# Scaling attention probabilities on GpSimd before their transposes, instead of scaling the output

## What was changed

The factor is now computed for each unit (`unit_scale`), and GpSimd multiplies the unit's probabilities by it in place (`prob_scale`) before TensorE transposes them. `zb`, its copy and the multiplication of the output are gone, and the output is split straight from PSUM. The probabilities have three buffers instead of two. On GpSimd the weight pieces are interleaved with the units. The gates of the first batch are computed ahead of the first unit.

```diff
-        pr = [main(f"pr{r}", [P, UC * P]) for r in range(2)]
+        PR = 3
+        pr = [main(f"pr{r}", [P, UC * P]) for r in range(PR)]
...
-        AHEAD = [v0[5], fill[0].pop(0)]
-        order += [("att", 0), ("att", 1)] + AHEAD
+        AHEAD, fill[0] = fill[0], []
+        order += [("att", 0), ("att", 1)] + AHEAD + [("att", 2)]
         for u_ in range(NU + 3):
             if u_ < NU:
                 order += [("prT", u_, 0), ("prT", u_, 1)]
-                if u_ + 2 < NU:
+                if 0 < u_ < NU - 2:
                     order.append(("att", u_ + 2))
                 order += fill[u_]
...
-                order += [("zb", u_ // 2 - 1), ("pv", u_ // 2 - 1)]
+                order.append(("pv", u_ // 2 - 1))
...
-            for j in range(N_FIRST, NPIECE):
+            def prob_scale(u_):
+
+                pool.wait_ge(pscale_ok, u_ + 1)
+                for k_, i, c0 in unit_tiles(u_):
+                    cols = slice(c0, c0 + (i + 1) * P)
+                    nc.gpsimd.tensor_scalar(pr[u_ % PR][:, cols], pr[u_ % PR][:, cols], pscale[:, u_, k_:k_ + 1], None,
+                                            ALU.mult).then_inc(scaled_ok, 1)
+
+            prob_scale(0)
+            for u_ in range(NU - 1):
+                prob_scale(u_ + 1)
+                for j in piece_at.get(u_, []):
+                    piece_lo(j)
+            for j in range(piece_at[NU - 1][0], NPIECE):
                 piece_lo(j)
...
+            def unit_scale(u_):
+
+                after_read(dve, ("att", u_))
+                _, p, _, e = units[u_]
+                nc.vector.tensor_scalar(pscale[:, u_, :], rowsum[:, u_, :], 1e-9, None, ALU.add).then_inc(pstep, 1)
+                dve.wait_ge(pstep, 2 * u_ + 1)
+                nc.vector.reciprocal(pscale[:, u_, :], pscale[:, u_, :]).then_inc(pstep, 1)
+                dve.wait_ge(pstep, 2 * u_ + 2)
+                nc.vector.tensor_tensor(pscale[:, u_, :], pscale[:, u_, :], gate[:, tile_slice(u_ // 2), 2 * p + e],
+                                        ALU.mult).then_inc(pscale_ok, 1)
...
+            gates_rank(0)
             softmax_max(0)
             softmax_max(1)
-            gates_rank(0)
+            gates_norm(0)
+            unit_scale(0)
+            softmax_max(2)
             for u_ in range(NU + 3):
...
-                if u_ % 2 == 1 and u_ < NU:
-                    prob_scale(u_ // 2)
                 if u_ < NU:
                     prT_evac(u_)
                 if u_ % 2 == 1 and 3 <= u_ < NU - 1:
                     y_lo((u_ - 3) // 2)
-                if u_ + 2 < NU:
+                if 0 < u_ < NU - 2:
                     softmax_max(u_ + 2)
+                if u_ + 1 < NU:
+                    unit_scale(u_ + 1)
...
-                if u_ % 2 == 0 and 2 <= u_ <= NU:
-                    y_scale(u_ // 2 - 1)
...
                     _, u_, g = key
-                    if g == 0:
-                        after_read(pe, ("att", u_))
+                    pe.wait_ge(scaled_ok, 2 * u_ + 1 + g)
                     ps = claim(key)
```

More of the change, by code:

```diff
@@ L94, in mlstm_moe_mixer @@
         rowsum = sb("rowsum", [P, NU, 2])
-        pscale = sb("pscale", [P, NW, 2, 2])
-        pwide = [sb(f"pwide{r}", [P, 2, 2, EH]) for r in range(2)]
+        pscale = sb("pscale", [P, NU, 2])
         class Region:
@@ L179, in mlstm_moe_mixer @@
         UC = CHUNKS + 1
-        pr = [main(f"pr{r}", [P, UC * P]) for r in range(2)]
+        PR = 3
+        pr = [main(f"pr{r}", [P, UC * P]) for r in range(PR)]
         RT = 3
         prT = [main(f"prT{r}", [P, UC, P]) for r in range(RT)]
-        zb = [main(f"zb{r}", [P, 2, P]) for r in range(2)]
-        yf = [main(f"yf{r}", [P, 2, P]) for r in range(2)]
         y_last = [[main(f"y_{nm}{r}", [P, 2, P], F32R) for nm in ("hi", "lo")] for r in range(2)]
@@ L290, in mlstm_moe_mixer @@
                (v0[1], "S1"), (("back", L), "B6"), (v0[2], "B4"), (k1, "B5"), (q0, "S0"), (q1, "S1"), (("xT", L), "B7"),
-               (v0[3], "B4"), (v0[4], "B6")]
+               (v0[3], "B4"), (v0[4], "B6"), (v0[5], "B5")]
         order += [key for key, _ in end]
@@ L395, in mlstm_moe_mixer @@
                 take(key, ("B4", "B5", "B6", "B7", "S0", "S1"))
-            elif kind in ("vproj", "qkproj", "prT", "zb", "pv", "x2", "tok1", "ch1"):
+            elif kind in ("vproj", "qkproj", "prT", "pv", "x2", "tok1", "ch1"):
                 take(key, ("B4", "B5", "B6", "B7"))
@@ L461, in mlstm_moe_mixer @@
         pscale_ok = sem("pscale_ok")
+        scaled_ok = sem("scaled_ok")
         fin_ok = sem("fin_ok")
@@ L471, in mlstm_moe_mixer @@
         k_twice = sem("k_twice")
-        y_lo_ok = sem("y_lo_ok")
         x2_hi_ok = sem("x2_hi_ok")
@@ L863, in _ @@
             v_evac(v0[4])
+            v_evac(v0[5])
             def gate_exp(b):
@@ L872, in softmax_exp @@
                 act.wait_ge(max_ok, u_ + 1)
-                if u_ >= 2:
-                    after_pe(act, ("prT", u_ - 2, 1))
+                if u_ >= PR:
+                    after_pe(act, ("prT", u_ - PR, 1))
                 for k_, i, c0 in unit_tiles(u_):
                     cols = slice(c0, c0 + (i + 1) * P)
-                    last = nc.scalar.activation(pr[u_ % 2][:, cols], ps[:, cols], ACT.Exp,
+                    last = nc.scalar.activation(pr[u_ % PR][:, cols], ps[:, cols], ACT.Exp,
                                                 bias=negmax[:, u_, k_:k_ + 1], accum_out=rowsum[:, u_, k_:k_ + 1])
@@ L887, in prT_evac @@
                                      ACT.Copy).then_inc(free(key), 1)
[L889 to L894, removed]
             def y_hi(w):
-                after_read(act, ("pv", w))
+                ps = wait_filled(act, ("pv", w))
                 if x2_after(w) and x2_after(w - 2):
                     after_pe(act, ("x2", x2_after(w - 2)[-1]))
-                nc.scalar.activation(y_parts(w)[0], yf[w % 2][:, :, :], ACT.Copy).then_inc(y_hi_ok, 1)
+                nc.scalar.activation(y_parts(w)[0], ps[:, 0:2 * P].rearrange("p (a t) -> p a t", t=P), ACT.Copy)\
+                    .then_inc(y_hi_ok, 1)
             def x2_hi(n):
@@ L912, in _ @@
             after_read(act, ("xT", NT - 1))
+            gate_exp(0)
             softmax_exp(0)
-            v_evac(v0[5])
             for u_ in range(NU + 3):
@@ L920, in _ @@
                 if u_ == 0:
-                    gate_exp(0)
+                    for key in AHEAD:
+                        qk_hi(key)
                 if u_ < NU:
                     prT_evac(u_)
-                    for key in (AHEAD[1:] if u_ == 0 else []) + fill[u_]:
+                    for key in fill[u_]:
                         (qk_hi if key[0] == "qkproj" else v_evac)(key)
@@ L932, in _ @@
                         x2_hi(n)
-                if u_ % 2 == 0 and 2 <= u_ <= NU:
-                    zb_evac(u_ // 2 - 1)
                 if u_ in (NU - 2, NU):
@@ L1246, in prT_evac @@
                                       ps[:, 0:4 * P].rearrange("p (a t) -> p a t", t=P)).then_inc(free(key), 1)
[L1248 to L1266, removed]
@@ L1268, in y_scale @@
-            def y_scale(w):
-                ps = wait_filled(dve, ("pv", w))
[L1271 to L1278, removed]
+            def unit_scale(u_):
[7 more added lines that the diff above has]
+                                        ALU.mult).then_inc(pscale_ok, 1)
@@ L1279, in y_lo @@
+            def y_lo(w):
+                ps = wait_filled(dve, ("pv", w))
                 dve.wait_ge(y_hi_ok, w + 1)
                 hi, lo = y_parts(w)
-                rest(lo, yf[w % 2][:, :, :], hi, y_lo_ok)
+                rest(lo, ps[:, 0:2 * P].rearrange("p (a t) -> p a t", t=P), hi, free(("pv", w)))
             x2_count = [0]
@@ L1302, in residual @@
                 nc.vector.tensor_tensor(u[:, n, :], ps[:, 0:D], as_f32(x2[0][:, n, :]), ALU.add).then_inc(free(key), 1)
+            gates_rank(0)
             softmax_max(0)
             softmax_max(1)
-            gates_rank(0)
+            gates_norm(0)
+            unit_scale(0)
+            softmax_max(2)
             for u_ in range(NU + 3):
-                if u_ - 1 in GATES_AT:
+                if u_ - 1 in GATES_AT[1:]:
                     gates_norm(GATES_AT.index(u_ - 1))
-                if u_ % 2 == 1 and u_ < NU:
-                    prob_scale(u_ // 2)
                 if u_ < NU:
@@ L1315, in _ @@
                     y_lo((u_ - 3) // 2)
-                if u_ + 2 < NU:
+                if 0 < u_ < NU - 2:
                     softmax_max(u_ + 2)
-                for key in (AHEAD[1:] if u_ == 0 else []) + fill.get(u_, []):
+                if u_ + 1 < NU:
+                    unit_scale(u_ + 1)
+                for key in (AHEAD if u_ == 0 else []) + fill.get(u_, []):
                     if key[0] == "qkproj":
@@ L1577, in step @@
                     for j in range(lo, hi):
-                        last = nc.tensor.transpose(ps[:, (j - lo) * P:(j - lo + 1) * P], pr[u_ % 2][:, j * P:(j + 1) * P],
```

(4 more changed lines are left out.)

## The program it belongs to

```python
for e in range(E):
    q = x @ wq[e]
    k = x @ wk[e]
    v = x @ wv[e]
    scores = scale * (q @ k.transpose(0, 2, 1))
    scores = np.where(causal, -1000000000.0, scores)
    scores = scores - scores.max(-1, keepdims=True)
    a = np.exp(scores)
    a /= a.sum(-1, keepdims=True) + 1e-09
    ye = a @ v @ wo[e]
    for kk in range(K):
        mask = topk[:, :, kk] == e
        out += mask[..., None] * w[:, :, kk:kk + 1] * ye
```

## Baseline

| | value |
|---|---|
| median of three runs | 353.63 us |
| profiled execution, its own time | 353.65 us |
| its span in the profile | 351.9 us |
| TensorE matmul (PE) busy | 342.8 us, 97% |
| TensorE weight load (PEld) busy | 302.3 us, 86% |
| VectorE (DVE) busy | 195.1 us, 55% |
| ScalarE (ACT) busy | 164.8 us, 47% |
| GpSimd (POOL) busy | 64.3 us, 18% |
| chain that ended last, share of TensorE | 88% |

### Its profile

One profiled execution on the slowest core, in us unless ns is written; L12 is line 12 of the kernel. 1 busy time (PEld: TensorE's weight loads), 2 busy tenths in 40 slices (PEclk: granted clock), 3 DMA queues, 4 the chain that ended last, 5 costly groups with the idle time before them and its releaser, 6 DMA issues.

```text
span 351.9 us, 7529 instructions
## 1 busy us (share of the span) xinstructions
PE 342.8 (97%) x2908; PEld 302.3 (86%) x2908; DVE 195.1 (55%) x450; ACT 164.8 (47%) x378; POOL 64.3 (18%) x82
## 2 busy tenths in 40 slices
PE   7999999999899999999999999999999999999996
PEld 3788888899789889888889998898989899998985
DVE  6888988867895886887964446221214112141212
ACT  5476767555687776666674366321112121211110
POOL 4266354122012222000014435110000000000000
PEclk9999999999999999999999999999999999999999
DMA  5968545200131430140002414100002000020002
GB/s 146 273 221 256 167 120 147 62 0 2 40 96 46 93 91 2 22 112 4 2 2 81 131 45 115 35 3 0 0 2 75 2 0 0 2 75 2 0 0 75
DMA packets 12290, 22.38 MB, mean 64 GB/s; under 512 B 1472, under 2 KB 8640, under 8 KB 12256
## 3 DMA queue, kind: packets, MB, share of 16 engines
q1 hardware_dynamic: 12256, 21.92, 21.6%
HBM read 17.59 MB, written 1.97 MB: 56 GB/s over the span
## 4 chain that ended last, share of the span: by engine, by line
PE 88%; DVE 4%; ACT 2%; issue 2%; DMA 1%; SPq 1%; POOL 0%; DVEq 0%; POOLq 0%; ACTq 0%
PE psS L1673 18%; PE psB L1382 17%; PE psBcell L1382 15%; PE psS L1382 8%; PE psS L1409 4%; PE psBcell L1435 3%; PE psBcell L1595 3%; PE psBcell L1578 3%; PE psB L1595 2%; PE psB L1578 2%; PE psBcell L1427 2%; PE psS L1471 2%; PE psS L1478 2%; PE psS L1473 1%; PE psB L1447 1%
## 5 line engine op out<-in xcount | busy, mean ns | idle before, releaser
L1673 PE MATMUL psS<-w_ch_hi,rT_lo 128*128 128x320 f32 x144 | 44.5, 309 | 0.0
L1673 PE MATMUL psS<-w_ch_lo,rT_hi 128*128 128x320 f32 x144 | 44.4, 309 | 0.0
L1673 PE MATMUL psS<-w_ch_hi,rT_hi 128*128 128x320 f32 x144 | 44.3, 308 | 0.0
L1369 DVE SCALAR_TENSOR_TENSOR rT_lo<-psB,rT_hi 128x512 fp32r<-128x512 f32 x18 | 12.5, 692 | 51.4 <-ACT rT_hi L978 51.4
L1369 DVE SCALAR_TENSOR_TENSOR rT_lo<-psBcell,rT_hi 128x512 fp32r<-128x512 f32 x18 | 12.5, 692 | 45.4 <-ACT rT_hi L978 45.4
L978 ACT ACTIVATE rT_hi<-psB 128x512 fp32r<-128x512 f32 x18 | 10.8, 599 | 52.1 <-PE psB L1382 52.1
L877 ACT ACTIVATE pr<-psS,negmax 128x768 f32<-128x768 f32 (+5 forms) x48 | 30.1, 638 | 9.9 <-issue 5.0
L978 ACT ACTIVATE rT_hi<-psBcell 128x512 fp32r<-128x512 f32 x18 | 10.8, 599 | 49.7 <-PE psBcell L1382 49.7
L636 POOL TENSOR_TENSOR w_ch_lo<-raw,w_ch_hi 128x640 fp32r<-128x640 f32 (+1 forms) x10 | 16.8, 1678 | 72.7 <-ACT w_ch_hi L728 72.6
L1382 PE MATMUL psS<-ks,qs 128*128 128x512 f32 (+3 forms) x128 | 29.2, 353 | 0.4 <-DVE qs L1150 0.4
L1236 DVE TENSOR_REDUCE negmax<-psS 128x1 f32<-128x768 f32 (+5 forms) x48 | 27.6, 616 | 2.5 <-PE psS L1568 2.5
(11 more groups left out here) (307 smaller groups left out, 876.2 us busy)
## 6 DMA issues: line engine op xcount, KB each, us to landing
kq<-in_k_q SPq DMA_DIRECT2D x24, 160.0 KB
ks<-ks SPq DMA_DIRECT2D x6, 384.0 KB, 4.3
vone<-in_v SPq DMA_DIRECT2D x12, 164.0 KB
knat<-in_kn SPq DMA_DIRECT2D x12, 160.0 KB
sig<-in_og SPq DMA_DIRECT2D x6, 320.0 KB, 5.6
raw<-in_w_ch SPq DMA_DIRECT2D x6, 320.0 KB, 3.0
out_x<-fin SPq DMA_DIRECT2D x12, 160.0 KB, 1.9
raw<-in_w_tok SPq DMA_DIRECT2D x4, 384.0 KB, 3.3
```

The costliest lines, as they stand in the source:

```text
L1369: nc.vector.scalar_tensor_tensor(rT[t % RR][1][:, :], ps[:, :], 0.0, as_f32(rT[t % RR][0][:, :]), ALU.max, ALU.subtract).then_inc(free(key ...
L1673: last = nc.tensor.matmul(ps[:, 512 * (a % 2):512 * (a % 2) + D], lw, rw, start=(m == 0 and j == 0), stop=(m == CM - 1 and j == 2))
```

## Forecast, written ahead of the run

The prediction took TensorE to set the pace, with a new serial chain making it wait: 15 us plus 10 us for the pairs, 3 us at the start, less 3.2 us removed, gives 25 us more, 378 us (range 364 to 392).

## Measured

Slower: a run takes 18.4% more time than it did.

The changed kernel takes 418.88 us, the median of four runs (416.26 to 420.59), against 353.63 us: 1.184 times as long, with a 95% interval of 1.180 to 1.188, or 65.2 us more. The profiled execution took 420.59 us.

A forecast was written before the change was run, and what follows sets the result against it.

The forecast's parts named there:

- TensorE set the pace, and the order gave each unit about a period of slack: Attention stage: TensorE busy 10.00 of 10.00 us, each unit given about one period between its scores and its transposes.
- The chain and its links: Between a unit's scores and the next transposes: maximum 1.15 us, scale about 0.55 us, GpSimd's pass; 2.7 us with handovers.
- GpSimd's pass at "about 0.7 us for 640 columns": GpSimd's scaling of a unit before its transposes, priced from casts of 289 ns for 128 columns and 502 ns for 384.
- that sum: Per unit: 2.7 us from scores to transposes plus 2.0 us of transposes and scores, so no unit shorter than 4.7 us.
- The pairs of units, 15 us without projections and 10 us with them: Attention units: four pairs without projections go from 5.7 to 9.4 us each; seven with projections lose about 1.4 us each.
- The start, "3 us": Start of the attention stage: the first unit now waits for the gates, which loses 3 us.
- The removed transposes, 3.2 us: TensorE: 24 transposes of widened scales go, saving about 3.2 us, priced at 0.93 us for seven.

## Afterwards

### Why the prediction was wrong in size and right in direction

**The main cause.** The prediction was 25 us more, and the kernel took 65.2 us more. The multiplication on GpSimd became a link of a serial chain through every unit: scores, maxima, scale, GpSimd, transposes, next scores. It is serial because VectorE computes the scale of unit u+1 only behind the maxima of unit u+2, and GpSimd's two tiles take 2.78 us a unit. With VectorE's two steps exchanged and GpSimd's pass cut to one column a tile (the other columns left unscaled), the kernel took 358.8 us instead of 418.9: 60.1 of the 65.2 us of loss are gone, what the clock costs (below) among them. Each edit alone gave back a part: the exchange 34.7 us (384.2 us), the short pass 46.6 us (372.3 us). Their sum, 81.3 us, is more than both together give, since the loss can be won back only once: with both edits TensorE sets the pace again where projections stand between the units (10.00 of 10.00 us busy between 150 and 160 us).

**TensorE set the pace, and the order gave each unit about a period of slack.** This premise was right: TensorE was busy 10.00 of 10.00 us between 170 and 180 us before. The change used the slack up, and the waits ahead of the transposes became 47.7 us, put down to GpSimd.

**The chain and its links.** The prediction had them right, link by link: maxima 1.16 us, scale about 0.55 us with gaps, GpSimd, transposes, scores stand one behind the other in the chain of waits of the changed kernel.

**GpSimd's pass at "about 0.7 us for 640 columns".** This is the step that failed. The prediction took the price from casts on GpSimd, which grow by 0.83 ns a column. The multiplication by a column of factors grows by 2.50 ns a column: 1.88 us for 640 columns, 2.78 us for both tiles of a unit. The sum also counted the first tile only, while the last three transposes wait for the second. So a unit without projections became 6.2 us at full clock, where the prediction had 4.7 us. The rest of that sum was sized about right: with GpSimd's pass cut to 285 ns a tile and the order as changed, four pairs of units without projections took 9.1 us each (164.96 to 201.48 us between their output products), where the prediction had 9.4 us with its 0.7 us; the granted clock was 0.87 there (170 to 200 us). A nearer row stood in the trace before, GpSimd's subtraction of two tiles, 1.56 us for 640 columns:

```profile
L636 POOL TENSOR_TENSOR w_ch_lo<-raw,w_ch_hi 128x640 fp32r<-128x640 f32 x6 | 9.4, 1564 | 17.1 <-ACT w_ch_hi L728 17.1
```

The Trainium skill ("GPSIMD Engine Reference", "4.1 Engine selection") calls an elementwise operation on GpSimd about twice as slow as on VectorE with two inputs and, with one input, roughly at line rate. The trace before agrees with the first half: this subtraction grows by 2.2 ns a column on GpSimd (1564 ns for 640, 1848 ns for 768), VectorE's by 1.1 ns (419 ns for 256, 488 ns for 320). The casts agree with the second half, at 0.83 ns a column. The multiplication, which reads one tile and one factor a row, doesn't if it counts as an operation with one input: it took 2.50 ns a column, and the measurement decides.

**The pairs of units, 15 us without projections and 10 us with them.** The prediction had the four pairs without projections lose 3.7 us each and the seven with them 1.4 us each, since the projections hide most of the chain. From one output product to the next, the four lost 7.1 us each (28.4 us) and the six that can be read in this way 4.7 us each (28.4 us). That follows from the same step: 1.5 us more in each unit is 3 us more in each pair, which the projections couldn't cover too; the lower clock adds to it. With the short pass and the order as changed, these six pairs lost about 0.5 us each (103.59 to 164.96 us, against 100.02 to 158.58 us before).

**The clock.** It was left out of the sum. TensorE's mean granted clock was 0.943 over the run and 0.85 from 200 to 220 us, a mix of the two levels of 1.2 and 2.4 GHz, after gaps of up to 4 us in which TensorE waited for GpSimd. Then the transposes and scores, which are on the chain, run slower too: three transposes took 0.90 us instead of 0.55 us. With products of zeros in the gaps the clock was 1.00 in that stretch and the kernel took 412.3 us, 4.1 us of it lost to the products at the start, so the clock cost some 11 us, an estimate from these two numbers. The Trainium skill ("TensorE: Matmul & The Clock Gate", "What's actually happening") says that activity releases a clock that is throttled otherwise; this pair of runs agrees.

**The start, "3 us".** About right for the first transposes, which wait for the gates and for GpSimd: they began at 92.55 us instead of 88.36, 4.2 us later, of which 2.7 us stay when the order is exchanged and the pass is short. By the first output product it was 9.5 us, since the chain and the lower clock (0.66 from 92.5 to 99 us) act in the first pair already.

**The removed transposes, 3.2 us.** In the changed kernel no gain is seen: TensorE stood waiting where they had been. With both edits, where TensorE is full, it is: the six pairs with projections took 56.89 us instead of 58.56, 1.67 us less, about what the twelve transposes removed there come to at 0.93 us for seven (1.6 us). The start and the last four pairs lose more than that, so even then the kernel was 5.1 us slower than before.

### What to carry to other kernels

When work is moved to an idle engine, draw the ring of waits that it joins and add the links; busy shares say nothing here, since GpSimd ended at 31% of the span and stood idle 92.1 us for its input while TensorE waited for it. Take the price of an engine from rows of the same kind of operands, not of the cheapest instruction that it ran, and count every instruction that the next step waits for. In a list that an engine runs in order, ask of each new step what the step ahead of it waits for: one exchange of two steps was worth 34.7 us here, and still 13.5 us with the pass on GpSimd cut short.

### What the runs showed of the hardware that was not expected

GpSimd's multiplication of a tile by one factor a row costs 2.50 ns a column (603 ns for 128, 2203 ns for 768), more than its product of two whole tiles in the same kernel (1275 ns for 512 columns, where the multiplication takes 1563 ns). Its two tiles took 2.78 or 2.79 us in all 24 units, and no more in 23 of 24 (2.92 us in one) with the two steps exchanged, where VectorE's maxima ran beside it. One column costs 285 ns.

A gap on TensorE can cost twice, once as a wait and once more through the clock: fourteen products of 128x512 took 5.39 us when TensorE came out of its gaps (granted clock 0.58) and 3.19 us later in the same run (1.00).
